# Gate products of w2 by block transposes, routing batch by batch, tables in parts and filled waits in a spectral mixture-of-experts kernel

## Chip, cores and metric

One core of one Trainium2 chip. The metric is the device time of one execution in microseconds (us); the median of three is given.

## What is computed

Three stages on x of 4 x 2496 x 256 in fp32: a spectral layer, a mixture of 8 experts with top-1 routing, and a second mixture in which every expert takes exactly a capacity of 1248 tokens, chosen greedily by logit.

```
X = rfft(x, axis=1)
Yr = Xr @ w_r - Xi @ w_i + b_r;  Yi = Xr @ w_i + Xi @ w_r + b_i
y = irfft(soft_threshold(Yr + 1j * Yi))           # lambda 0.01
logits = y @ w_gate + modality_bias[modality_id]
e = argmax(logits); g = softmax(logits)[e]
z = g * (relu(y @ w1[e]) @ w2[e])                 # experts 256 -> 1024 -> 256
logits2 = z @ moe2_w_gate                         # greedy assignment, 1248 each
out = relu(z @ moe2_w1[e2]) @ moe2_w2[e2]
```

## The kernel before

**Engines.** Every engine has its own hand-written stream, and the order of work is the order of the text, with semaphores between engines. DMAs are issued from SP's queue (SyncE) and POOL's (GpSimd); each queue issues in order and stands still at a wait.

**Spectral layer.** A length of 2496 is 39 x 64. `first_pair(p)` (L985) is a 39-point transform of a pair of columns: one fp32 matmul of 512 columns, 44 in all, 11 for each of 4 batches. SP stores the results of a batch in DRAM in three chunks (`store_stage1`, L731) and loads them again across (`load_unit`, L743), since the 64-point transform needs another layout. The loop over 40 units (L1098; 10 for each batch, 2 slots each) does `dft64_unit(u + 1)`, `mix_unit(u)` (24 fp32r matmuls in high and low parts), `idft64_unit(u - 1)`, then, by the lists `S1_STEPS` and `S3_STEPS`, first-stage pairs of the next batch and `third_step`s of the batch before. A third step (L1031) is an inverse 39-point matmul of 512 columns, four transposes of the rows of the step before, and the gate logits of the one before that. ACT and DVE copy and split between them. The tables `dft64` and `idft64` (1.3 MB each) come in with one DMA each; `idft64` is loaded on SP after all units of batch 0 (L795 to L796), and x of batch 1 is loaded between the stores of batch 0 (L792 to L794):

```python
for i in range(3):
    store_stage1(0, i)
    load_x(1, i)
load_units(0)
```

POOL's queue stores the result of every unit (L932); SP loads it for stage 3 (`load_stage3`, L756) when all of a batch is stored.

**After unit 39.** The steps of batch 3 remain, 17 with the last of batch 2 (L1113). Between them lies the product of each expert's w2 with the second gate: the second mixture's logits are taken from the hidden layer of the first (w2 @ w_gate2 stands as 8 more columns beside w2). An expert has two halves. For each, PE makes 8 fp32 transposes of 128x128 into PSUM (`w2_transpose`, L1078), DVE copies them (L1589), and PE makes 16 matmuls with 8 moving columns (`w2_gate2`, L1089). `W2_HALVES` spreads the 16 halves over the steps; four stand before the first step of batch 3. POOL loads each expert's w2 when its buffer is free (L704).

**Routing of mixture 1.** DVE alone, after the last step, on all 88 columns of 117 tokens (117x704 operations over the experts): the maximum, the choice, a scan that counts (L1594 to L1608), on PE two small matmuls for offsets (L1123), then on DVE the place of each token, the expert of each tile of 256 rows (L1638 to L1642), the expanded `iotac` (L1645), and one-hot lists in 4 pieces (L1646), which PE sums up with 88 bf16 matmuls of 184 columns (L1129). The list goes to POOL, which gathers tile 0 (L942).

**Mixture 1** is a loop of 46 tiles: per tile 48 matmuls for the hidden layer (`hidden`, L1154), 48 for the result (L1173).

**Mixture 2.** The experts' tokens are found by a search for the threshold of the logit, 4 bits in each of 8 rounds and a last one: DVE compares (L599), PE counts (`select_count`, 23 bf16 matmuls, L1192), DVE reduces (L605 to L614), PE spreads (`select_total`, L1201). For the first expert these 9 rounds stand alone (L1288); for the others they run under the matmuls of the expert before.

Of the kernel before, what the change touches and what calls it, by code (L numbers as in the profile page):

```python
# [32 lines left out]
P = 128  # L33
# [28 lines left out]
S1_STEPS = (2, 2, 2, 2, 1, 1, 1, 0, 0, 0)  # L62
S3_STEPS = (0, 0, 0, 1, 1, 2, 2, 2, 1, 2)
# [10 lines left out]
NEG = -1.6e38  # L74
LOWEST = -1.5e38
W2_HALVES = (1, 1, 1, 4, 1, 1, 1, 1, 1, 1, 1, 1, 1, 1, 0, 0, 0)
# [83 lines left out]
def first_pairs(u):  # L160

    b, q = divmod(u, SLOTS // 2)
    if b >= BATCH - 1:
        return range(0)
    at = (b + 1) * PB + sum(S1_STEPS[:q])
    return range(at, at + S1_STEPS[q])

# [11 lines left out]


def w2_halves(n):

    at = sum(W2_HALVES[:n])
    return range(at, at + W2_HALVES[n])

# [6 lines left out]
def build(nc, A, out):  # L192
# [10 lines left out]
    with ctx:  # L203
# [68 lines left out]
        w2f = carve(region_a, E * KF * D + 2 * KD * D, 2 * KF * D).rearrange("p (u k d) -> p u k d", u=2, k=KF)  # L272
# [16 lines left out]
        wg2 = sb("wg2", [P, KD, E])  # L289
# [4 lines left out]
        w2d = region_c[:, 0:KD * 512].rearrange("p (k f) -> p k f", k=KD)  # L294
        xtt = region_c[:, 5376:5376 + 2 * 4 * TP].rearrange("p (u q c) -> p u q c", u=2, q=4)

        zeros = carve(region_b, b0, 870)
        b0 += 870
# [13 lines left out]
        b0 += GC * E  # L312
        b_vin = b0 = max(b0, E * KD * F + 2880)
# [13 lines left out]
        mx = rc(GC)  # L327
        dd = rc(GC * E).rearrange("p (j e) -> p j e", e=E)
        ex = rc(GC * E).rearrange("p (j e) -> p j e", e=E)
        wq = rc(GC * E).rearrange("p (j e) -> p j e", e=E)  # L330
        cm = rc(GC)
        oh = rc(GC * E).rearrange("p (e j) -> p e j", e=E)
        onesw = rc(GC * E)
        sc = rc(GC * E).rearrange("p (e j) -> p e j", e=E)
        sprev = rc(E)
        rcnt = rc(E)
        tots = rc(E)
        cmpt = rc(E * T1)
# [3 lines left out]
        gsum = rc(GC)  # L342
# [10 lines left out]
        LB = NT * LC // 2  # L353
        c0 = max(c0, 5 * LB)
        gbuf = rc(GC)
# [20 lines left out]
        assert a1 <= RA  # L376
        iotac = carve(region_b, b_vin, P * LP // 2).bitcast(BF16).rearrange("p (r c) -> p r c", c=LP)
# [106 lines left out]
        s_d64 = sem("dft64_in")  # L484
        s_i64 = sem("idft64_in")
# [45 lines left out]
        s_wf = [sem(f"w2_to_transpose_in{u}") for u in range(2)]  # L531
        s_wt = sem("w2_transposed")
        s_wtc = sem("w2_transposed_copied")
# [187 lines left out]
        def _(sp):  # L721
# [59 lines left out]

            sp.dma_start(dft39[:, :], A["dft39"]).then_inc(s_c39, 16)
# [4 lines left out]
            sp.dma_start(region_c[:, 0:SLOTS * P], A["dft64"]).then_inc(s_d64, 16)  # L787
            sp.dma_start(ident[:, :], A["ident"]).then_inc(s_gin, 16)
            sp.dma_start(wg2[:, :, :], A["moe2_w_gate"].rearrange("(k p) e -> p k e", p=P)).then_inc(s_gin, 16)
# [64 lines left out]
            for i in range(3):  # L854
                store_rows(BATCH - 1, i)
                load_w1(1 + i)
            for e in range(4, E):
                load_w1(e)
# [3 lines left out]
            sp.wait_ge(s_gb, 1)  # L862
# [11 lines left out]
            sp.wait_ge(s_te, 1)  # L874
            load_w2(0)
# [31 lines left out]
        def _(pool):  # L907

            pool.memset(ones[:, :], 1.0).then_inc(s_ones, 1)
# [15 lines left out]
            for u in range(UN):  # L925
                b, q = divmod(u, QN)
                if u == 2 * QN:
                    load_w2f(pool, 0)
                    load_w2f(pool, 1)
# [6 lines left out]
            for e in range(2, E):  # L936
                load_w2f(pool, e)
# [43 lines left out]
        def _(pe):  # L981
# [12 lines left out]

            def dft64_unit(u):
                b, q = divmod(u, QN)
                pe.wait_ge(s_zt[q], 32 * (b + 1))
# [23 lines left out]
            def idft64_unit(u):  # L1021
                q = u % QN
                pe.wait_ge(s_y, u + 1)
# [46 lines left out]
            def w2_transpose(n):  # L1070

                e, half = divmod(n, 2)
                pe.wait_ge(s_wf[e % 2], 16 * (e // 2 + 1))
                if n:
                    pe.wait_ge(s_wtc, n)
                for k in range(KD):
                    for f in range(4):
                        last = pe.transpose(ps[:, k, f * P:(f + 1) * P],  # L1078
                                            w2f[:, e % 2, 4 * half + f, k * P:(k + 1) * P], ident[:, :])
                last.then_inc(s_wt, 1)  # L1080

            def w2_gate2(n):

                if n == 0:
                    pe.wait_ge(s_zv, PAIRS // 2)
                pe.wait_ge(s_wtc, n + 1)
                for f in range(4):
                    for k in range(KD):
                        last = pe.matmul(ps[:, 3, (4 * n + f) * E:(4 * n + f + 1) * E],  # L1089
                                         w2d[:, k, f * P:(f + 1) * P], wg2[:, k, :],  # L1090
                                         start=(k == 0), stop=(k == KD - 1))
# [774 lines left out]
```

## Time and profile before

| | us |
|---|---|
| median of 3 runs | 1783.94 |
| lowest and highest | 1776.34, 1784.36 |
| the profiled execution | 1779.8 |
| its span, first to last instruction | 1777.8 |
| PE busy | 1596.1 (90%) |
| DVE busy | 1106.5 (62%) |
| ACT, POOL busy | 677.6, 472.7 |
| mean granted clock of PE, of 2.4 GHz | 0.923 |

Times in the profile count from the first instruction. The work lies in it as follows: the first stage of batch 0 to 22.9 us, the loop over units to 325.5, third steps and w2 to 433.6, routing to 496.8, tiles to 1053.6, the first selection to 1131, the experts of mixture 2 to the end. "PE busy" is modelled: matmuls overlap, so it does not say that PE is at its peak. The granted clock is 1.00 at 2.4 GHz and 0.50 at 1.2 GHz. In rows of the chain of waits each piece is what ended last before the next one could start.

### The profile page before, as it was taken

Reading aid. Unit: us, or ns where it says so; the run is one execution under the profiler, and the core shown is the slowest. Engines: PE = TensorE matmul, PEld = TensorE weight load, DVE = VectorE, ACT = ScalarE, POOL = GpSimd, SP = SyncE. Lnnn points to the kernel's source line nnn. Section 1 sums busy time; section 2 is a strip of 40 time slices with the busy share of each in tenths; the row PEclk is TensorE's granted clock in tenths of the full one; section 3 lists DMA queues with packets and bytes.
Section 4 is the critical chain, followed back from the end, with each engine's and each line's share of the span. In section 5 each row is a group of like instructions: output and inputs, shape, how many; then the busy total and the mean of one; then the engine's idle time right before and its main releaser. Section 6 shows DMA issues by size and latency. Waiting matters only on the chain.

```text
span 1777.8 us, 35623 instructions
## 1 busy us (share of the span) xinstructions
PE 1596.1 (90%) x12748; PEld 1469.1 (83%) x12748; DVE 1106.5 (62%) x2265; ACT 677.6 (38%) x1322; POOL 472.7 (27%) x441
## 2 busy tenths in 40 slices
PE   2899999997679999999999972699999999989998
PEld 0788889886279999999999972588888897979998
DVE  1464435223666776676677666887777778686751
ACT  0223333211046676676666640223131313131331
POOL 1121211100044434434434410305050413222252
PEclk7899999776589999999999985799999999999999
DMA  8667754655034444444444420111111111212210
GB/s 228 199 191 224 234 174 118 173 169 188 25 85 142 132 124 136 136 131 125 142 130 121 141 72 29 49 49 59 49 59 51 56 59 49 67 41 75 79 59 30
DMA packets 117286, 195.51 MB, mean 110 GB/s; under 512 B 16141, under 2 KB 94478, under 8 KB 113142
## 3 DMA queue, kind: packets, MB, share of 16 engines
q1 hardware_dynamic: 96134, 142.36, 25.1%
q0 software_dynamic: 21056, 51.80, 10.6%
q8 instruction: 68, 1.11, 0.3%
q14 instruction: 28, 0.23, 0.0%
HBM read 139.92 MB, written 54.19 MB: 109 GB/s over the span
## 4 chain that ended last, share of the span: by engine, by line
PE 76%; DVE 17%; DMA 3%; issue 2%; SPq 1%; ACT 0%; POOLq 0%; POOL 0%; DVEq 0%
PE ps L1173 15%; PE ps L1154 15%; PE ps L1250 10%; PE ps L1236 6%; PE ps L1017 6%; DVE region_b L599 3%; PE ps L1213 3%; PE ps L1041 3%; PE ps L1192 2%; DVE hidden_low L1755 2%; PE ps L1089 2%; PE ps L1027 2%; PE ps L1002 2%; PE ps L991 2%; PE ps L1062 2%
## 5 line engine op out<-in xcount | busy, mean ns | idle before, releaser
L945 POOL DMA_INDIRECT region_a<-rows_mixed,rows_of_tile_now x92 | 137.8, 1498 | 377.3 <-DVE rows_of_tile_now L1680 267.7
L960 POOL DMA_INDIRECT region_b<-rows_after_moe,rows_of_expert x80 | 97.3, 1217 | 501.5 <-DVE rows_of_expert L701 479.6
L1173 PE MATMUL ps<-tile_w_high,tile_hidden_high 128*128 128x264 f32 x736 | 212.9, 289 | 0.0
L1154 PE MATMUL ps<-tile_x_high,tile_w_high 128*128 128x256 f32 x736 | 209.4, 285 | 2.0 <-issue 2.0
L1154 PE MATMUL ps<-tile_x_low,tile_w_high 128*128 128x256 f32 x736 | 209.4, 284 | 0.0
L1154 PE MATMUL ps<-tile_x_high,tile_w_low 128*128 128x256 f32 x736 | 209.3, 284 | 0.0
L1173 PE MATMUL ps<-tile_w_low,tile_hidden_high 128*128 128x264 f32 x736 | 209.0, 284 | 0.0
L1173 PE MATMUL ps<-tile_w_high,tile_hidden_low 128*128 128x264 f32 x736 | 208.8, 284 | 0.0
L1250 PE MATMUL ps<-expert_w_high,hidden_high 128*128 128x256 f32 (+1 forms) x640 | 190.5, 298 | 0.0
L1697 DVE TENSOR_TENSOR tile_w_low<-region_a,tile_w_high 128x1024 fp32r<-128x1024 f32 x92 | 114.0, 1240 | 119.3 <-ACT tile_w_high L1381 118.9
L1250 PE MATMUL ps<-expert_w_low,hidden_high 128*128 128x256 f32 (+1 forms) x640 | 184.5, 288 | 0.0
L1250 PE MATMUL ps<-expert_w_high,hidden_low 128*128 128x256 f32 (+1 forms) x640 | 184.0, 287 | 0.0
L1442 ACT ACTIVATE hidden_high<-ps 128x416 fp32r<-128x416 f32 x192 | 99.4, 518 | 195.9 <-PE ps L1236 195.9
L1236 PE MATMUL ps<-tokens_high,expert_w_high 128*128 128x416 f32 x384 | 147.5, 384 | 4.6 <-DVE tokens_low L1748 3.8
L1154 PEld LDWEIGHTS ps<-tile_x_high,tile_w_high 128*128 128x128 f32 x736 | 142.0, 193 | 2.3 <-issue 2.3
L1154 PEld LDWEIGHTS ps<-tile_x_low,tile_w_high 128*128 128x128 f32 x736 | 142.1, 193 | 0.0
L1154 PEld LDWEIGHTS ps<-tile_x_high,tile_w_low 128*128 128x128 f32 x736 | 142.0, 193 | 0.0
L1173 PEld LDWEIGHTS ps<-tile_w_high,tile_hidden_high 128*128 128x128 f32 x736 | 139.0, 189 | 0.0
L1173 PEld LDWEIGHTS ps<-tile_w_low,tile_hidden_high 128*128 128x128 f32 x736 | 138.9, 189 | 0.0
L1173 PEld LDWEIGHTS ps<-tile_w_high,tile_hidden_low 128*128 128x128 f32 x736 | 138.2, 188 | 0.0
L1236 PE MATMUL ps<-tokens_high,expert_w_low 128*128 128x416 f32 x384 | 135.1, 352 | 0.0
L1236 PE MATMUL ps<-tokens_low,expert_w_high 128*128 128x416 f32 x384 | 135.1, 352 | 0.0
(231 smaller groups left out, 3970.8 us busy)
## 6 DMA issues: line engine op xcount, KB each, us to landing
region_a<-in_moe_w SPq DMA_DIRECT2D x46, 1024.0 KB, 5.4
region_c<-in_moe_w SPq DMA_DIRECT2D x16, 1024.0 KB, 6.3
rows_after_moe<-region_a SPq DMA_DIRECT2D x46, 260.0 KB, 2.4
region_b<-stage_out SPq DMA_DIRECT2D x80, 128.0 KB, 3.0
stage_out<-region_a POOLq DMA_DIRECT2D x80, 128.0 KB, 3.4
region_a<-in_moe_w POOLq DMA_DIRECT2D x8, 1024.0 KB, 7.0
region_b<-in_moe_w SPq DMA_DIRECT2D x8, 1024.0 KB, 11.9
stage_out<-region_b SPq DMA_DIRECT2D x24, 320.0 KB
```

The costliest lines, as they stand in the source:

```text
L599: v.tensor_tensor(geb[:, 0:NT, :], bc_e(best, NTH), bc_c(at, NTH), ALU.is_ge).then_inc(s_ge, 1)
L945: pool.indirect_dma_start(xs[:, s, :], None, rows1, bass.IndirectOffsetOnAxis(ap=idx_now[:, s:s + 1], axis=0), bounds_check=TP * GC, oob_i ...
L960: pool.indirect_dma_start(xg[0:m, q, :], None, rows2, bass.IndirectOffsetOnAxis(ap=list_i[0:m, q:q + 1], axis=0), bounds_check=NT * P - 1, ...
L1017: last = pe.matmul(ps[:, 1, a * D:(a + 1) * D], lhs, w[:, r, k, :], start=(n == 0), stop=(n == len(parts) - 1))
L1041: pe.matmul(ps[0:m, 5, :], idft39[0:ZP, 0:m], vin[0:ZP, c % 2, j:j + 2, :].rearrange("p j d -> p (j d)"), start=True, stop=True).then_inc( ...
L1154: last = pe.matmul(ps[:, 1 + f // 2, f % 2 * TR:(f % 2 + 1) * TR], w[:, k, f * P:(f + 1) * P], x[:, k, :], start=(n == 0), stop=(n == len( ...
L1173: last = pe.matmul(ps[:, 5 + s, 0:DG], h[:, f, s * P:(s + 1) * P], w[:, f, :], start=(f + n == 0), stop=(f == KF - 1 and n == 2))
L1213: last = pe.matmul(ps[:, 6, 64:64 + 2 * QT], row1h[:, g % 3, :, c - lo], lst[:, :, :, c], start=(c == 0), stop=(c == NT - 1))
L1236: last = pe.matmul(ps[:, 1 + n % 3, 0:CH], w[:, kk, f * P:(f + 1) * P], x[:, kk, c * CH:(c + 1) * CH], start=(i == 0), stop=(i == len(part ...
L1250: last = pe.matmul(ps[0:m, 4 + q % 2, 0:D], h[:, f, q * P:q * P + m], w[:, f, :], start=(f + i == 0), stop=(f == KF - 1 and i == 2))
L1442: act.activation(hth[:, f, c * CH:(c + 1) * CH], ps[:, 1 + n % 3, 0:CH], ACT.Relu).then_inc(s_hh, 1)
L1697: v.tensor_tensor(w2tl[:, ks, 0:D], w2now[:, ks, :], w2th[:, ks, 0:D].bitcast(F32), ALU.subtract).then_inc(s_w2tl, 1)
```

## The change

**w2.** Halves, PE transposes and their PSUM copies go. Each expert's w2 is loaded by four DMAs of 32 partitions, with rows so placed that one DVE transpose of all 32x32 blocks (128x2048 fp32) brings the contracted dimension onto partitions. The gate's weights stand as 8 stationary blocks of 128x32 (`wg2r`, zeros but for four 32-row blocks; four DMAs on SP and a memset on POOL), and PE makes 8 accumulating fp32 matmuls with 256 moving columns for each expert. At the end ACT copies the 32 x 2048 results in 4 pieces and PE transposes 16 pieces of 32x128 (`w2_gate2_columns`). DVE's transposes stand after units 28, 31, 34 and 37 and after third steps 29, 33, 36 and 39; PE's products one unit later, before step 33, after the last step, and two behind the offsets of the routing.

**Routing.** Choice, counts and softmax weights go batch by batch; the first three batches stand between third steps inside the loop, `iotac` and some memsets at unit 10. Only base offsets and places stay at the end. The experts of tiles are computed behind the lists, so the wait for them, and SP's load of tile 0's w2 with it, comes later.

**Start.** The two tables come in three parts (slots 0 to 4, 4 to 12, 12 to 20). x of batch 1 is no longer loaded between the stores of batch 0 but between the loads of batch 0's units; its 11 pairs move by one unit (`S1_FIRST`). SP's order of the loads of w1 changes: 0, 5, 6, 7, 4, then after the seventh block transpose 1, 2, 3.

**Fills.** PE gets matmuls of the identity with itself (128 fp32 columns, result unused) in front of waits: 16 before step 33, 8 before the counts, 30 before tile 0, 24 before the rounds of the first selection, and in each of the 9 rounds 2 before and 9 after the total.

The diff, cut to its core:

```diff
-W2_HALVES = (1, 1, 1, 4, 1, 1, 1, 1, 1, 1, 1, 1, 1, 1, 0, 0, 0)
+S1_FIRST = (0, 2, 2, 2, 3, 2, 0, 0, 0, 0)
+SLOT_PARTS = ((0, 4), (4, 12), (12, SLOTS))
+ROUTE_AT = [PB * (b + 1) + 1 for b in range(BATCH)]
+W2_UNIT = (28, 31, 34, 37)
+W2_LOAD = {20: 0, 30: 1, 33: 2, 36: 3, 39: 7}
+W2_EARLY = {31: 4, 34: 5, 37: 6}
+W2_STEP = {29: 4, 33: 5, 36: 6, 39: 7}
+FILL_STAGE3 = 16
+FILL_COUNTS = 8
+FILL_TILE = 30
+FILL_KEYS = 24
+FILL_TOTAL = 2
+FILL_ROUND = 9
...
         def load_w2f(q, e):
-            if e >= 2:
-                q.wait_ge(s_wt, 2 * e - 2)
-            q.dma_start(w2f[:, e % 2, :, :], A["moe_w2"][e].rearrange("(k p) d -> p k d", p=P)
-                        ).then_inc(s_wf[e % 2], 16)
+            for i in range(4):
+                q.dma_start(w2src[e][32 * i:32 * i + 32, :].rearrange("r (k d) -> r k d", k=KF),
+                            A["moe_w2"][e].rearrange("(i k r) d -> i r k d", i=4, k=KF)[i]).then_inc(s_wf[e], 16)
...
             for i in range(3):
                 store_stage1(0, i)
-                load_x(1, i)
-            load_units(0)
-            sp.dma_start(region_c[:, SLOTS * P:2 * SLOTS * P], A["idft64"]).then_inc(s_i64, 16)
+            load_slots("dft64", dft64, s_d64, 1)
+            for i in range(3):
+                sp.wait_ge(s_zst[i], 16 * GROUPS)
+            load_unit(0, 0)
+            load_unit(0, 1)
+            load_slots("idft64", idft64, s_i64, 1)
+            load_x(1, 0)
+            load_unit(0, 2)
+            load_slots("dft64", dft64, s_d64, 2)
+            load_unit(0, 3)
+            load_x(1, 1)
+            load_slots("idft64", idft64, s_i64, 2)
+            load_unit(0, 4)
+            load_unit(0, 5)
+            load_x(1, 2)
+            for q in range(6, QN):
+                load_unit(0, q)
+            sp.wait_ge(s_gz, 1)
+            for i in range(4):
+                sp.dma_start(wg2r[32 * i:32 * i + 32, :, i * E:(i + 1) * E],
+                             A["moe2_w_gate"].rearrange("(j r) e -> r j e", r=32)).then_inc(s_gin, 16)
...
+            def fill(n, bank):
+                for _ in range(n):
+                    pe.matmul(ps[:, bank, 0:P], ident[:, :], ident[:, :], start=True, stop=True)
+
+            def w2_gate2(e):
+                if e == 0:
                     pe.wait_ge(s_zv, PAIRS // 2)
+                    pe.wait_ge(s_za, PAIRS // 2)
+                if e == len(W2_UNIT):
+                    pe.wait_ge(s_low, UN)
+                    pe.wait_ge(s_ub, UN)
+                    pe.wait_ge(s_vb, UN)
+                pe.wait_ge(s_wt, e + 1)
+                half = slice(e % 2 * D, e % 2 * D + D)
+                for j in range(D // 32):
+                    last = pe.matmul(ps[0:4 * E, (3, 4, 0, 1)[e // 2], half], wg2r[:, j, :],
+                                     w2t[e][:, j * D:(j + 1) * D], start=(j == 0), stop=(j == D // 32 - 1))
                 last.then_inc(s_wg, 1)
...
             idft64_unit(UN - 1)
-            for n, t in enumerate(third_steps(UN)):
+            for t in third_steps(UN):
+                if t == (BATCH - 1) * PB:
+                    w2_gate2(4)
+                    fill(FILL_STAGE3, 2)
                 third_step(t)
-                for half in w2_halves(n):
-                    if half:
-                        w2_gate2(half - 1)
-                    if half < 2 * E:
-                        w2_transpose(half)
-
-            pe.wait_ge(s_cnt, 1)
+
+            w2_gate2(5)
+            fill(FILL_COUNTS, 2)
+            pe.wait_ge(s_cnt, BATCH)
...
+            w2_gate2(6)
+            w2_gate2(7)
+            w2_gate2_columns()
             for g in range(LCH):
...
+            fill(FILL_TILE, 2)
             pe.wait_ge(s_route, 1)
...
+            fill(FILL_KEYS, 4)
             for r in range(ROUNDS):
                 select_count(0, r)
+                fill(FILL_TOTAL, 4)
                 select_total(0, r)
+                fill(FILL_ROUND, 4)
...
+            def w2_blocks(e):
+                v.wait_ge(s_wf[e], 64)
+                if 0 < e < len(W2_UNIT):
+                    v.wait_ge(s_wg, e)
+                if e == E - 1:
+                    v.wait_ge(s_wg, 5)
+                v.transpose(w2t[e].rearrange("p (j k r) -> p j k r", k=KF, r=32),
+                            w2src[e].rearrange("p (k j c) -> p j k c", k=KF, c=32)).then_inc(s_wt, 1)
```

## Rows read from the trace of the kernel before

**Rows 1.** Stages of the whole program; columns: us, busy per engine, clock, DMA share, GB/s.

```profile
107.00:320.00 213.00, 212.96 (x1506) 182.42 (x1505) 102.36 (x230) 73.92 (x126) 37.77 (x62) 1.00 0.61 186
328.30:330.20 1.90, 1.90 (x17) 1.40 (x15) 1.38 (x3) 0.60 (x1) 0.00 (x0) 1.00 0.81 285
341.00:366.00 25.00, 21.05 (x97) 19.84 (x97) 3.85 (x4) 0.56 (x1) 1.78 (x2) 0.50 0.72 202
433.60:445.10 11.50, 1.02 (x4) 0.92 (x4) 10.76 (x17) 1.27 (x2) 0.00 (x0) 0.50 0.88 351
445.10:459.90 14.80, 0.00 (x0) 0.00 (x0) 14.12 (x27) 2.00 (x2) 0.00 (x0) 0.50 0.24 74
460.00:489.00 29.00, 28.97 (x88) 12.63 (x88) 13.75 (x12) 0.00 (x0) 0.00 (x0) 0.50 0.00 0
1062.00:1104.00 42.00, 12.63 (x210) 10.65 (x207) 25.95 (x86) 0.00 (x0) 0.00 (x0) 0.50 0.00 1
```

**Rows 2.** Chain that ended last, start of the program; start us, us, what.

```profile
24.71 17.63 DMA stage_out<-region_b
...
55.46 7.18 DMA region_c<-in_idft
...
96.11 6.23 DMA stage_out<-region_b
```

**Rows 3.** Timeline of PE, its first 64-point transform; start us, us, then its idle time.

```profile
46.29 2.05 PE L1002 MATMUL ps<-region_c,region_b 128*128 128x128 f32 x8 [23.36 <-DMA region_b<-stage_out]
```

**Rows 4.** The same chain, one unit of the spectral loop.

```profile
107.81 2.87 PE ps L1017 x24
...
110.68 0.86 PE ps L1027 x4
...
111.55 0.89 PE ps L1002 x8
```

**Rows 5.** The same chain, end of the loop, a w2 half, last third step.

```profile
324.64 0.87 PE ps L1027 x4
...
347.65 3.58 PE ps L1089 x16
...
431.85 1.76 PE ps L1055 x8
```

**Rows 6.** Timeline, DMA issues on POOL and SP behind the loop's end.

```profile
326.44 1.20 POOL L932 DMA_DIRECT2D stage_out<-region_a  x2 [1.60 <-ACT region_a L1322]
...
332.75 1.03 SPq L769 DMA_DIRECT2D region_a<-stage_out  x3
```

**Rows 7.** Groups of DVE instructions, 433.6 to 461 us: busy us, mean ns.

```profile
L1626 DVE TENSOR_REDUCE region_c<-region_c 117x88 f32<-117x704 f32 x1 | 1.8, 1848 | 0.0
...
L1645 DVE CAST region_b<-iota 128x3072 bf16<-128x3072 f32 x1 | 1.7, 1695 | 0.0
...
L1625 DVE TENSOR_TENSOR region_c<-region_c 117x704 f32<-117x704 f32 x1 | 0.9, 892 | 0.0
```

**Rows 8.** The same chain, list, first tile, and a hidden layer in the tile loop.

```profile
459.92 29.06 PE ps L1129 x88
...
496.77 1.10 PE ps L1140 x4
...
499.83 7.98 PE ps L1154 x48
...
514.05 5.75 PE ps L1154 x48
```

**Rows 9.** Timeline of DVE and PE in selection rounds, last row in the expert loop.

```profile
1063.34 0.20 DVE L611 STREAM_TRANSPOSE region_c<-region_c 32x32 f32<-32x32 f32 x1
...
1064.20 0.18 PE L1201 MATMUL ps<-region_c 15*128 15x1 bf16 x1 [1.42 <-DVE region_c L614]
...
1066.86 1.33 PE L1192 MATMUL ps<-region_b 128*32 128x60 bf16 x23 [2.48 <-DVE region_b L599]
...
1139.05 0.77 PE ps L1192 x23
```

More of the change, by code:

```diff
@@ L164, in first_pairs @@
         return range(0)
-    at = (b + 1) * PB + sum(S1_STEPS[:q])
-    return range(at, at + S1_STEPS[q])
+    steps = S1_STEPS if b else S1_FIRST
+    at = (b + 1) * PB + sum(steps[:q])
+    return range(at, at + steps[q])
 def third_steps(u):
@@ L312, in build @@
         b0 += GC * E
+        ddb = carve(region_b, b0, JB * E).rearrange("p (j e) -> p j e", e=E)
+        b0 += JB * E
+        exb = carve(region_b, b0, JB * E).rearrange("p (j e) -> p j e", e=E)
+        b0 += JB * E
+        wqb = carve(region_b, b0, JB * E).rearrange("p (j e) -> p j e", e=E)
+        ohe = carve(region_b, b0, JB * E).rearrange("p (e j) -> p e j", e=E)
+        b0 += JB * E
+        scb = carve(region_b, b0, JB * E).rearrange("p (e j) -> p e j", e=E)
+        b0 += JB * E
+        onesw = carve(region_b, b0, JB * E)
+        b0 += JB * E
+        mxb = carve(region_b, b0, JB)
+        b0 += JB
+        cmb = carve(region_b, b0, JB)
+        b0 += JB
+        gsum = carve(region_b, b0, JB)
+        b0 += JB
+        sprev = carve(region_b, b0, E)
+        b0 += E
+        cntb = carve(region_b, b0, E)
+        b0 += E
+        rcnt = carve(region_b, b0, E)
+        b0 += E
+        gbuf = carve(region_b, b0, GC)
+        b0 += GC
+        own = carve(region_b, b0, GC)
+        b0 += GC
+        a2 = E * KF * D + 2 * KD * D + 2 * KF * D
+        oh = carve(region_a, a2, GC * E).rearrange("p (b j e) -> p b j e", b=BATCH, e=E)
+        a2 += GC * E
+        off = carve(region_a, a2, BATCH * E).rearrange("p (b e) -> p b e", e=E)
+        a2 += BATCH * E
+        assert a2 <= RA
         b_vin = b0 = max(b0, E * KD * F + 2880)
@@ L874, in _ @@
             sp.wait_ge(s_te, 1)
+            sp.wait_ge(s_wgc, 1)
             load_w2(0)
@@ L1068, in _ @@
                 first_pair(p)
[L1070 to L1080, printed above, removed]
@@ L1096, in _, with w2_gate2_columns @@
+            def w2_gate2_columns():
+                pe.wait_ge(s_g2c, E // 2)
+                for e in range(E):
+                    gate = ps[:, 3, e * KF * E:(e + 1) * KF * E].rearrange("p (i h c) -> p h i c", i=4, h=2)
+                    for h in range(2):
+                        last = pe.transpose(gate[:, h, :, :], gsum2[0:4 * E, e, h * P:(h + 1) * P], ident[0:4 * E, 0:4 * E])
+                last.then_inc(s_g2t, 1)
             dft64_unit(0)
@@ L1339, in third_copy, with batch_exp @@
                                    ps[:, 6, 0:4 * TP].rearrange("p (q c) -> p q c", q=4), ACT.Copy).then_inc(s_xtt, 1)
+            def batch_exp(b):
+                act.wait_ge(s_d, b + 1)
+                act.activation(exb[0:TP, :, :], ddb[0:TP, :, :], ACT.Exp).then_inc(s_exp, 1)
             for p in range(1, PB, 2):
@@ L1356, in _ @@
                 third_copy(t)
[L1357 to L1359 removed]
+                if t == ROUTE_AT[BATCH - 2]:
+                    batch_exp(BATCH - 2)
+            batch_exp(BATCH - 1)
+            for u in range(2):
+                act.wait_ge(s_vst[u], 32 * (QN // 2) * BATCH)
+            for n, bank in enumerate((3, 4, 0, 1)):
+                act.wait_ge(s_wg, 2 * n + 2)
+                act.activation(gsum2[0:4 * E, 2 * n:2 * n + 2, :].rearrange("p e c -> p (e c)"), ps[0:4 * E, bank, :],
+                               ACT.Copy).then_inc(s_g2c, 1)
+            act.wait_ge(s_g2t, 1)
             act.activation(w2g.rearrange("p e k c -> p (e k c)"), ps[:, 3, :], ACT.Copy).then_inc(s_wgc, 1)
@@ new lines, in route_gate, with route_step @@
+            def route_gate(b):
+                bs = slice(b * JB, (b + 1) * JB)
+                v.tensor_reduce(own[T, bs], wqb[T], AX.X, ALU.add)
+                v.wait_ge(s_exp, b + 1)
+                link(v.tensor_reduce(gsum[T], exb[T], AX.X, ALU.add))
+                link(v.tensor_scalar(gsum[T], gsum[T], 1e-9, None, ALU.add))
+                v.reciprocal(gbuf[T, bs], gsum[T]).then_inc(s_gb, 1)
+                v.wait_ge(s_gb, b + 1)
+            def route_step(t):
+                for b in range(BATCH - 1):
+                    if t == ROUTE_AT[b]:
+                        route_choice(b)
+                    if t == ROUTE_AT[b] + 1:
+                        route_count(b)
+                        route_gate(b)
```

201 lines of the change are left out of this document (108 added, 93 removed).

## Prediction

> **What bounds the kernel now.** I read the windows first [rows 1]. TensorE (PE) is busy without a gap at 2.4 GHz in the spectral loop (107 to 320 us), so there only its own work counts. Around it lie stretches where it is busy little or at half clock: 341 to 366 (84% busy, granted clock 0.50), two DVE stretches, 433.6 to 445.1 and 445.1 to 459.9, in which DVE is busy over 90% and PE nearly idle, 29 us of list matmuls at 0.50, and 42 us of selection rounds at 0.50. Then the chain of waits for the start [rows 2]: the stores of stage 1 land at 42.3 us, 17.6 us after the last issue that the chain follows, and the inverse table at 62.64. PE waits 23.36 us before its first 64-point transform [rows 3].
>
> **Start.** The input queue is in order: ahead of the last store stand x of batch 1 (2.6 MB) and the rest of `dft64` (1.05 MB of 1.31). The change puts about 3.1 MB of it behind the stores (keeping one part of each table, 0.5 MB, ahead). At 0.2 to 0.3 MB/us that is 10 to 15 us. A store in a quiet queue lands 6.2 us after its issue [rows 2], so nothing ends before 24.7 + 6.2 = 30.9. I take 31 for the 42.3 of before. The first transform started 3.9 us after the landing (46.29 [rows 3]), now 35. From there, unit 0 takes the 9.2 us that it took before (46.29 to 55.5, at half clock for the most part, without its two first-stage pairs, which came behind it and are moved), then unit 1's forward transform and mix 0.9 + 2.9 [rows 4]: the first inverse transform starts at 48.0. Before, it waited for the table until 62.68. That is 14.7, less 1.7 for two pairs that are now still to do (one is a 512-column matmul, as long as the 0.86 of two of 256 columns [rows 4]). Gain 13.0; ends 8 (inputs of batch 1 late) and 17. What is late next is x of batch 1: by the order of the queue some 2 MB after the stores, 9 us at 0.23 MB/us, wanted at 48. It fits. The gate blocks (four DMAs of 32-byte pieces) lengthen SP's queue by about 2 us ahead of the tables and of batch 1's stores; SP has shed far more.
>
> **Gate products inside the loop.** An expert costs 8 fp32 matmuls of 256 columns at 0.43 (0.86 for two [rows 4]), 3.44 us, in place of 2 halves of 8 transposes and 16 matmuls. Four experts move into the loop after units 28, 31, 34, 37, on an engine with no gap: +13.8. Lower end 13.8, as nothing is removed there; upper end 20, if DVE or the load holds each up by 1.5 us. POOL issues 4 DMAs where it issued 1; beside 1.20 us of stores per unit [rows 6] there is room, but the new load sits ahead of the next store.
>
> DVE's transpose of 128x2048 fp32 has no row of its size. 32 elements took 0.20 [rows 9], a 704-wide fp32 operation 0.89 [rows 7], so 1.03 ns an element beyond the first 32: an estimate of 2.3 us. Upper end: 64 blocks each paid like the row, 0.20, is 12.8. I take 2.3, the price per element that all wide fp32 rows show; DVE is busy 102 of 213 us in the loop [rows 1] and the result is wanted one unit later, so it is free.
> The Trainium skill (Vector Engine (DVE) Microarchitecture Reference, section 3.8) has the 32x32 transpose pipelined at one element per cycle and lane; by that the sum would be the one made here, and by the 0.20 per block the last rival below.
>
> Routing per batch puts about 4.5 us of small DVE operations and one Exp into steps of batches 1 to 3 of the third stage, four times, three of them in the loop: under DVE's and ACT's idle half. The 1.7 us expansion [rows 7] goes to unit 10, free. The loop's end moves from 325.5 [rows 5] to 325.5 - 13.0 + 13.8 = 326.3.
>
> **From the loop's end to the last third step.** Before: 325.5 to 433.6, 108.1 us [rows 5]. It holds 17 steps and 16 halves; four halves take 25 us at half clock [rows 1], and of each 3.58 is its 16 gate matmuls alone [rows 5]. Now: 4 steps at 1.91 [rows 1] 7.6, gate product 3.4, fills 16 x 0.22 (128-column fp32: 0.89 for four [rows 4]) 3.5, together 14.6. Is the input there? It needs the last vector copy, POOL's issue (1.20 from 326.44), a landing, and SP's three loads, issued at 332.75 [rows 6], 7.2 us after the loop's end; with the landing some 12 to 16. So the fill stands where the wait is, and I take 15.5. Then 11 full steps at 1.91, 21.0; two last ones, paced by ACT's copy, 3; 2 for chunk 2 of the input, which can be loaded only after four steps; none for DVE's blocks (1.7 per 2.3 us spare, one each third step). Sum 41.5, gain 66.6. Ends 38 and 55.
>
> **Routing to the end of tile 0's hidden layer.** Before: 433.6 to 507.8 [rows 8], 74.2 us. Now, from the last step T: DVE has a quarter of the tokens. A 704-wide operation falls from 0.89 to about 0.38, and those that read across, 1.85 [rows 7], are avoided or quartered. Choice 2.2, count 1.8: counts at T + 4. PE's product and 8 fills end at T + 5.2, offsets at T + 5.9; DVE's remaining chain, 14.8 before [rows 1], loses 1.9 (a reduce that reads across, an add and the small ones that follow them), 1.8 (the expansion with its memset, put in unit 10) and 1.5 (the tiles' experts, put behind the list), and needs about 5 to the list and 4.7 for the first piece: T + 16. PE meanwhile does experts 6 and 7 (6.9), waits for ACT, and 16 small transposes (1.8): T + 15. Then the list: before 29.06 for 88, 0.33 each at half clock [rows 8]. I take the first quarter at full clock and the rest, whose DVE part (4.7) would leave PE idle, at half: T + 20.7 + 3 x 7.27 = T + 42.5. Ends: all at full and DVE-bound, T + 33.6; all at half, T + 45. Then 30 fills. The first tile's 48 matmuls took 7.98 against 5.75 later [rows 8], so some 4.6 us passed at half level: 11 fills at 0.43 and 19 at 0.22, 8.8, where 7.8 is waited (488.98 to 496.77). T + 51.3. Then 2.5 to the hidden layer (3.06 before, transposes at full clock) and 5.76: T + 59.6. Gain 14.6; ends 25 and 5.
>
> **Selection rounds.** Nine rounds; a count took 1.33 at half clock and takes 0.77 at full [rows 9]: 8 x 0.56 = 4.5, less 0.8 of smaller waits not shortened: 3.7. The fill after a total is 9 x 0.22 = 2.0 in a gap of 2.48, that before it 0.44 in 1.42 [rows 9]. Ends: gain 5, loss 12 (below).
>
> **Sum.** -13.0 + 13.8 - 66.6 - 14.6 - 3.7 = -84.1, against the profiled execution's 1779.8 (span 1777.8 and 2.0 around it): **1696**. The median of three runs is 4 us above that execution. About 0.5% is what a measurement of this kernel can tell from no change. The expert loops (508 on) are not touched.
>
> **Rivals.**
> A: bytes bound the transition. From the loop's end to T the queues carry batch 3's input 2.6 MB, rows out 3.4, w2 2.1, w1 3.1 and more: 11 MB. The stretch 341 to 366 moved 202 GB/s at 0.72 share, 433.6 to 445.1 351 [rows 1]: 31 to 55 us. For it: before these hid under w2 work. Against: w1 is not wanted until later. Price up to 13: 1709. Chance 0.17.
> B: the third steps themselves fall to 1.2 GHz. Before the w2 work they ran at 1.00 [rows 1], but that was straight out of the loop; between halves the level moved. 11 steps at twice 1.91 are +21: 1717. The Trainium skill (TensorE: Matmul & The Clock Gate, Part 4) has it that the full clock doesn't engage for transposes; by that rule this case would come, as each step has four. Chance 0.10.
> C: the fills don't hold the level in the rounds. Nine fills at 0.43 are 3.9 in a gap of 2.48: the count comes 1.4 later, 8 times, +11, and the gain of 3.7 is gone: 1711. For it: beside the fills a round has little work for PE. Against: with them PE is busy 3.4 of 5 us, and dense. 0.10.
> D: the list runs at full level all through: 10 less, 1686. For: it starts from dense work. Against: 29 us of it never raised the level [rows 1]. 0.09.
> E, slower: the block transposes are paid per block. At 0.28 per block (0.20 [rows 9] and what an operation costs around it) an expert takes 17.9 on DVE, 15.6 over my estimate, 8 times, 125 us; the loop hides one unit's slack, about 4.4, four times, and the wait for batch 3's input 4. That is +103: 1799. It decides from about 0.27 a block. No wide row is priced so. 0.01.
> My forecast 0.51; other mishaps 0.02.
>
> **Range.** Forecast's own terms, their ends not all at once: 1682 to 1712. The cases above reach to 1717; with A in its upper part 1720. I give 1681 to 1720. Faster by over 0.5%: all but E and a part of the mishaps, 0.97; within 0.5% 0.01; slower by over 0.5% 0.02.
>
> **What would show it.** First 64-point transform at about 35 us, loop's end near 326; PE's last third step near 368 with granted clock 1.00 over the steps; the block transposes 2.2 to 2.4 us each; list matmuls 0.17 us at first, then 0.33; transposes of tile 0 near 419 and its hidden layer in 5.8 us; counts of 0.8 us in the rounds and PEclk 1.00 there. It is wrong if DVE's blocks take over 4 us, if PE waits for batch 3's chunks over 5 us, if the clock in the steps is below 0.9, or if the loop's units 28 to 39 have gaps over 3 us.

## The result and the profile after

The changed kernel takes 1763.98 us (median of four runs, 1761.63 to 1764.46); beside it the kernel before took 1784.15 (1776.34 to 1787.87). The ratio is 0.989, with a 95% interval of 0.9856 to 0.9924: 20 us faster, 1.1%. The forecast was 84 us faster, 1696 within 1681 to 1720. The direction held and the size did not: three quarters of the gain went missing. The profiled execution took 1763.64 us (span 1761.8, mean granted clock 0.941).

I read it in the order of the forecast's steps. First the windows, cut at the stage borders (columns as in [rows 1]: us, busy time and instructions of PE, PEld, DVE, ACT and POOL, granted clock, DMA share, GB/s):

```profile
92.00:108.00 16.00, 0.96 (x5) 0.87 (x5) 1.11 (x2) 0.60 (x1) 1.18 (x2) 0.62 0.68 234
108.00:113.00 5.00, 5.00 (x25) 5.00 (x25) 1.09 (x3) 0.60 (x1) 0.00 (x0) 0.50 0.65 199
113.00:285.00 172.00, 172.00 (x1180) 143.18 (x1179) 88.66 (x201) 59.07 (x101) 32.89 (x56) 1.00 0.63 191
285.00:297.00 12.00, 4.96 (x18) 2.51 (x17) 5.00 (x7) 0.60 (x1) 2.40 (x5) 0.73 0.94 196
297.00:355.00 58.00, 52.20 (x352) 41.96 (x351) 27.72 (x64) 14.36 (x25) 16.60 (x28) 0.94 0.64 149
...
378.00:425.00 47.00, 45.41 (x179) 32.03 (x178) 15.55 (x42) 14.69 (x27) 0.00 (x0) 0.51 0.60 203
425.00:440.00 15.00, 14.13 (x80) 8.25 (x78) 11.86 (x34) 1.59 (x4) 0.00 (x0) 0.93 0.54 213
440.90:470.00 29.10, 29.08 (x90) 13.28 (x91) 15.20 (x16) 2.00 (x2) 0.00 (x0) 0.50 0.11 37
```

Two holes now stand in what was a spectral loop without a gap [rows 1], at 92 to 107 us and at 285 to 297, and the third steps (378 to 425) run at half clock although PE is busy 45.4 of 47 us.

**The start.** Chain that ended last, from the last store of stage 1 on (start us, us, what), and, from its later part, the last store of batch 1:

```profile
23.84 7.50 DMA stage_out<-region_b
...
94.43 9.07 DMA stage_out<-region_b
```

Timeline of PE, the first 64-point transform of unit 0 and the first of unit 10 (which opens batch 1):

```profile
35.02 2.04 PE L1075 MATMUL ps<-region_c,region_b 128*128 128x128 f32 x8 [12.92 <-DMA region_b<-stage_out]
...
107.13 2.07 PE L1075 MATMUL ps<-region_c,region_b 128*128 128x128 f32 x8 [15.04 <-DMA region_b<-stage_out]
```

Up to here the forecast is met: stores down at 31.34 (31), first transform at 35.02 (35), against 46.29 [rows 3]. But unit 10 waits 15 us for batch 1's intermediate and starts at 107.13; before it started at 106.65. The 13 us were handed back in one piece. SP's queue says why (DMA issues: start us, us, line, count):

```profile
44.96 11.16 SPq L783 DMA_DIRECT2D region_b<-stage_out  x8
56.17 4.95 SPq L854 DMA_DIRECT2D region_b<-in_moe_w_gate  x4
...
68.04 7.36 SPq L872 DMA_DIRECT2D region_b<-in_moe_modality_id  x14
...
78.43 1.03 SPq L774 DMA_DIRECT2D stage_out<-region_b  x3
...
92.23 2.77 SPq L774 DMA_DIRECT2D stage_out<-region_b  x3
```

SP issues without a pause from 45 us on: eight reloads, four gate blocks, nine small tables, modality rows. Only then, at 78.43, come the first of batch 1's stores, 7.6 us later than in the kernel before (70.82 there). Between the first store and the last, at 92.23, SP spends 10.4 us on six loads of x. Before, the last store was issued at 95.41, and unit 10 waited 2.69 us for it; with PE now ahead of SP, the same store sets the same time.

**The gate products in the loop.** The same chain, around the first of them that waits:

```profile
279.25 1.73 POOL region_a L744 x3
280.98 10.07 DMA region_a<-in_moe_w
...
291.08 2.32 DVE region_a L1659
...
293.44 5.57 PE ps L1161 x16
```

The w2 matrix is asked for one unit ahead (POOL, L744), lands 10.07 us after its issue, and DVE's block transpose (L1659) and PE's product (L1161) stand in line behind it. The waits of DVE in 260 to 375 us (line waited for: us in total, times, longest), and PE's second wait of this kind:

```profile
DVE region_a L1659 <- DMA region_a<-in_moe_w: 18.2, 2, 10.0
```

```profile
348.16 5.52 PE L1161 MATMUL ps<-region_a,region_b 128*32 128x256 f32 x16 [5.80 <-DVE region_a L1659]
```

PE loses 7.04 and 5.80 us in two of four experts. The loop's last inverse transform ends at about 360.2, where 326.3 was forecast (timeline of PE; the third step behind it starts at 360.24):

```profile
359.37 1.04 PE L1101 MATMUL ps<-region_a,region_c 128*128 128x256 f32 x4
```
The block transpose itself takes 2.30 us each time, as costed.

**The third steps.** The chain from the last store of the loop on:

```profile
359.70 2.07 POOL region_a L744 x4
...
362.61 7.28 DMA stage_out<-region_a
...
370.64 7.00 DMA region_a<-stage_out
377.68 1.12 PE ps L1115 x2
...
413.60 1.71 PE ps L1115 x2
```

Timeline of PE at the border:

```profile
372.28 3.84 PE L1147 MATMUL ps<-ident 128*128 128x128 f32 x32
377.68 1.12 PE L1115 MATMUL ps<-region_a,idft 120*117 120x512 f32 x2 [1.56 <-DMA region_a<-stage_out]
```

The sixteen fills (32 passes) end 1.56 us before the data lands. The first of the eleven steps starts at full level and falls to half inside it; each of the ten behind it takes 3.7 us. The last third step ends at 422.96.

**Routing and list.** The list starts at 440.92, 18.0 after that: 8.0 are PE's gate product, fills and counts, and the rest is a chain of small DVE operations from 431.03 to 440.88; it takes 29.06 us for 88 matmuls, all of it at clock 0.50, as in [rows 8]. Tile 0's hidden layer starts at 481.25 and takes 5.76 us where it took 7.98 [rows 8]. With the same 30 fills it took 7.5 in numbers 1, 2, 5 and 10 below, so they don't hold the level in every execution.

**Rounds.** Timeline of PE, the first two rounds:

```profile
1041.56 1.33 PE L1275 MATMUL ps<-region_b 128*32 128x60 bf16 x23 [2.52 <-DVE region_b L636]
...
1044.43 4.12 PE L1147 MATMUL ps<-ident 128*128 128x128 f32 x18
1048.47 0.82 PE L1275 MATMUL ps<-region_b 128*32 128x60 bf16 x23
```

The first count is still at half clock and its fills are too, so the second count starts 6.91 us after the first, where the later ones start 4.70 apart; from the second on a count takes 0.8, as costed. The stage gains 1.6 us.

**Where the 68 us are.** In profiled executions the end of tile 0's hidden layer lies at 487.0; forecast 427.4. The 59.6 us between are 33.9 at the loop's end, 21.2 from there to the last third step (62.7 for 41.5), 4.4 from there on (64.0 for 59.6). The rounds miss 2. The rest, 5.5, lies in a stage whose code is the same in both: from its first matmul to the span's end the selected experts took 643.7 us before and 649.2 after. These are the windows over 643 us of it, of before and of after:

```profile
1134.00:1777.00 643.00, 598.38 (x5190) 552.69 (x5186) 456.21 (x1114) 184.64 (x387) 169.90 (x153) 0.98 0.17 55
```

```profile
1112.60:1755.60 643.00, 603.93 (x5188) 557.65 (x5186) 456.13 (x1114) 184.77 (x387) 169.06 (x153) 0.97 0.17 55
```

The same instructions, 5.5 us more of PE busy time and a mean clock lower by one hundredth. Over all fourteen traces of this study that stage takes 643.7 to 649.5 us. The thirteen with the change lie at 644.3 to 649.5 (645.6 and 645.8 in two of the experiments), and the one trace of the kernel before is the shortest. So I take the 5.5 us for scatter that comes with the granted clock; that they are not owed to the change is likely but not shown.

### The profile page after: what moved, and what is told of

It reads as the page before. It is cut to its first block, busy times and chain, and to the rows that moved or that the text cites. A ratio compares the mean times of both kernels' runs of the same rounds, so it can differ in the third digit from the quotient of the medians.

```text
span 1761.8 us, 35931 instructions
## 1 busy us (share of the span) xinstructions
PE 1631.5 (93%) x12862; PEld 1480.5 (84%) x12862; DVE 1111.0 (63%) x2316; ACT 680.6 (39%) x1329; POOL 481.2 (27%) x466
## 4 chain that ended last, share of the span: by engine, by line
PE 72%; DVE 16%; DMA 4%; SPq 4%; issue 2%; POOL 1%; ACT 0%; POOLq 0%; DVEq 0%
PE ps L1256 15%; PE ps L1237 15%; PE ps L1333 11%; PE ps L1319 7%; PE ps L1090 5%; PE ps L1296 3%; DVE region_b L636 3%; PE ps L1115 2%; PE ps L1275 2%; DVE hidden_low L1902 2%; PE ps L1058 2%; PE ps L1211 2%; PE ps L1136 2%; PE ps L1075 1%; PE ps L1129 1%
## 6 DMA issues: line engine op xcount, KB each, us to landing
region_b<-in_moe_w SPq DMA_DIRECT2D x8, 1024.0 KB, 10.4
```

## Experiments

Each starts from the changed kernel. The theory was three separate losses: SP's queue before unit 10, w2 asked for too late in the loop, half clock in the third steps. Ratios are to the kernel before, on the same chip. Timed ones have four runs.

**1. Batch 1's stores ahead of the small tables.**

```diff
+            store_stage1(1, 0)
+            load_x(2, 0)
...
-            for name, dst in (("idft39", idft39), ("before", before), ("fold", fold),
+            store_stage1(1, 1)
+            load_x(2, 1)
+            for name, dst in small[:4]:
...
+            store_stage1(1, 2)
+            load_x(2, 2)
+            for name, dst in small[4:]:
...
+            load_units(1)
```

With it DVE's bias table moves from unit 9 to unit 12, as the modality rows now come later.

> The changed kernel with SP's order mended: batch 1's three stores, batch 2's x and batch 1's loads are issued between the small tables instead of behind all of them (DVE's bias table moves from unit 9 to unit 12). Theory (the start's gain was given back because SP's queue, busy with 35 small DMAs from 56 to 78 us, stored batch 1 late): PE's idle stretch of 15 us before unit 10 shrinks to under 5, its first matmuls run at 2.4 GHz, and the execution is 10 to 15 us shorter than the changed kernel's 1764, about 1751. Rival (bytes bound that stretch whatever the order): unit 10 still starts at 104 us or later, and the time stays within 3 us of 1764.

Measured: 1750.76 us (1749.24 to 1751.51), ratio 0.9817 (0.9786 to 0.9849), 13 less than the changed kernel. PE's first transform of unit 10:

```profile
94.59 1.16 PE L1085 MATMUL ps<-region_c,region_b 128*128 128x128 f32 x8 [1.56 <-DMA region_b<-stage_out]
```

and SP's issues of the stores of batch 1, first and last:

```profile
59.86 1.04 SPq L774 DMA_DIRECT2D stage_out<-region_b  x3
...
81.01 1.37 SPq L774 DMA_DIRECT2D stage_out<-region_b  x3
```

The stores come 18.6 and 11.2 us earlier, unit 10 12.5 us earlier, and its wait falls from 15.04 to 1.56. The theory holds: order in the queue, not bytes, held unit 10.

**2. w2 loads one unit earlier.**

```diff
-W2_LOAD = {20: 0, 30: 1, 33: 2, 36: 3, 39: 7}
+W2_LOAD = {20: 0, 29: 1, 32: 2, 35: 3, 39: 7}
```

> The changed kernel with the loads of w2 of experts 1, 2 and 3 issued by POOL one unit earlier (29, 32, 35 for 30, 33, 36). Theory (DVE's block transposes wait for a load that is issued too late, and PE for them: 7.0 and 5.8 us in the loop): both waits go, the loop from unit 10 to its end shortens by 10 to 13 us, about 1752. Rival (the load is slow because two of them and x share the queues, so that an earlier issue lands hardly earlier): the waits shrink by less than half, at most 5 us.

Measured: 1746.00 (1743.57 to 1747.88), ratio 0.9789 (0.9756 to 0.9821), 18 less. DVE's waits in the same stretch as above:

```profile
DVE region_a L1659 <- DMA region_a<-in_moe_w: 0.9, 1, 0.9
```

18.2 us of waiting became 0.9, and PE no longer waits for DVE's blocks. It gives more than the 12.8 us of PE's own gaps, because behind each gap the product ran at half level (5.57 us where it takes 3.57).

**3. A longer fill ahead of step 33, and 4. fills inside the steps.** Number 3 closes the gap of 1.56 us; number 4 leaves a gap (2.65 us in its own trace) and puts three fills behind each step.

```diff
-FILL_STAGE3 = 16
+FILL_STAGE3 = 26
```

> The changed kernel with 26 fills for 16 before third step 33, so that PE has no idle gap in front of it (1.56 us before). Theory (the third steps alone don't hold the full clock, gap or not): the steps from 33 on still take 3.7 us each after the first few, granted clock 0.5 to 0.6, and the time is within 3 us of 1764. Rival (the gap made the clock fall, and steps without a gap keep it): the steps take 1.9 us, clock near 1.00, and the time is 18 to 20 us less, about 1745.

```diff
                 third_step(t)
+                if (BATCH - 1) * PB <= t < PAIRS:
+                    fill(3, 2)
```

> The changed kernel with 3 fills behind each third step of batch 3 (11 steps). Theory (the steps' own work is too thin for the full clock, more fp32 matmuls hold it): a step takes 1.9 + 0.65 = 2.6 us at clock 1.00 instead of 3.7, 12 us less over the 11 steps, about 1752. Rival (the clock stays at half whatever is added, or the steps are paced by something else): a step takes 3.7 + 1.3 = 5.0 us at half clock, 14 us more, about 1778.

Measured, 3: 1746.83 (1742.39 to 1762.82), ratio 0.9828 (0.9772 to 0.9884), 17 less; one of its four runs, at 1762.82, lay where the changed kernel lies, and its mean granted clock was 0.944 against 0.955 to 0.957 in the other three (0.940 to 0.943 in the changed kernel). Windows of its profiled execution, fills, steps, last steps:

```profile
371.00:378.00 7.00, 7.00 (x57) 6.27 (x55) 0.00 (x0) 0.00 (x0) 0.00 (x0) 1.00 0.91 280
378.00:400.00 22.00, 20.86 (x140) 13.40 (x139) 13.08 (x33) 11.34 (x21) 0.00 (x0) 1.00 0.76 254
400.00:420.00 20.00, 18.46 (x101) 11.09 (x100) 11.49 (x40) 4.10 (x8) 0.00 (x0) 0.91 0.90 341
```

Measured, 4: 1754.76 (1750.96 to 1755.47), ratio 0.9838 (0.9804 to 0.9872), 9 less. The fills bring the level up within the second step; from the third on a step runs at the full one:

```profile
383.02 1.50 PE L1147 MATMUL ps<-ident 128*128 128x128 f32 x6
384.32 1.91 PE L1115 MATMUL ps<-region_a,idft 120*117 120x512 f32 x2
...
387.49 0.84 PE L1147 MATMUL ps<-ident 128*128 128x128 f32 x6
388.16 1.02 PE L1115 MATMUL ps<-region_a,idft 120*117 120x512 f32 x2
```

My theory was that the steps' own thin work cannot hold the full level. Number 3 decides against it: with no gap ahead, the same steps run at 1.00. What they did not do is raise it once lost: 41 us of them in the changed kernel stayed at 0.50. So the rival is right: a gap ahead of these steps loses the level, and number 4 repairs the damage at the price of the fills.

The gap alone does not decide it. In number 1 PE waits as long, 1.56 us, ahead of unit 10, and the unit's dense work from 94.5 to 105 us runs at 1.00, as it did before behind a wait of 2.69. Ahead of tile 0's hidden layer 2.26 us did no harm in number 3 (464 to 470 us at 1.00), while 1.88 us did in number 10 (482 to 489.5 at 0.77). What decides between such cases no run here shows.

Number 3 also has ten more fills running into the steps; the gap and this dense work were not told apart.

The Trainium skill (TensorE: Matmul & The Clock Gate, Part 4) has it that the full clock doesn't engage for transposes. The trace agrees only in part: steps with four transposes each did not raise the clock from 0.50, but in number 3 they ran 22 us at 1.00. A step has other matmuls beside its transposes, so neither run tries the rule by itself.

**5. Numbers 1, 2 and 3 together**, with 28 fills instead of 26.

> The changed kernel with all three mendings: SP's order of q1, the earlier w2 loads of q2, and 28 fills before step 33. Theory (three separate losses behind one another on PE's path): they add up, 13 + 18 + 17 = 48 us off 1764, about 1716, with the loop's end near 329 us and the last third step near 371. Rival (they share a cause, DMA bandwidth around batch 3's input, so that an earlier loop only waits longer there): under 35 us off, above 1729.

Measured: **1715.44** (1711.12 to 1719.12), ratio 0.9608 (0.9586 to 0.9631). 13, 18 and 17 make 48, and 48.5 came. It beats both kernels, the changed one by 2.8%. Its windows over batch 1's start, the loop's end, the third steps and the list:

```profile
96.00:108.00 12.00, 12.00 (x87) 10.81 (x86) 7.69 (x18) 3.37 (x6) 2.80 (x5) 1.00 0.76 218
270.00:329.00 59.00, 59.00 (x408) 48.35 (x408) 33.09 (x75) 16.61 (x29) 21.14 (x37) 1.00 0.76 182
347.50:376.70 29.20, 26.48 (x177) 17.59 (x177) 13.43 (x35) 13.55 (x24) 0.00 (x0) 0.98 0.80 265
395.40:424.40 29.00, 29.00 (x89) 13.15 (x90) 15.15 (x16) 2.01 (x2) 0.00 (x0) 0.51 0.11 37
```

No hole in the loop, clock 0.98 in the steps; the list is as before.

**6. and 9. Fills inside the list.** Number 6: one fill after every fourth list matmul, to raise the level. Number 9: ten fills ahead of the list and one after every second matmul, to hold it (its edit is shown; number 6 has `c % 4` and not the ten).

```diff
+            fill(10, 2)
             for g in range(LCH):
...
+                    if c % 2 == 0:
+                        fill(1, 2)
```

> The changed kernel with one fill behind every fourth matmul of the list sum (24 fills over 88 matmuls). Theory (the list's matmuls are slow, 0.33 us, because the clock is at half, which fp32 fills lift): the level goes to 1.00 within the list, a matmul takes 0.17, DVE becomes the pace, and the list takes 20 to 24 us instead of 29, time 5 to 9 us less, about 1757. Rival (the matmuls are slow for another reason, their strided reads, or the clock stays down): the list takes 29 + 24 x 0.22 to 0.43 = 34 to 39 us, time 5 to 10 us more, about 1772.

> The changed kernel with 10 fills right before the list sum (in PE's 1.1 us of waiting for DVE's first piece, so that the full level is carried into it) and one fill after every second list matmul (44 more). It asks what a list matmul takes at 2.4 GHz, which no run has shown. Theory now (its 0.33 us is not the clock's, but that of its operands' strides): it takes 0.30 or more at full level too, and the list about 29 + 44 x 0.22 = 39 us. Rival (the forecast's: it halves with the clock): 0.17 to 0.20 at full level, and with the fills 24 us for the list.

Measured: 6: 1774.91 (1772.42 to 1775.62), ratio 0.9945 (0.9925 to 0.9966), 11 more than the changed kernel; the list stayed at 0.50 and paid for the fills. 9: 1774.96 (one run). Here the level was held, and that is what matters. A window and the timeline within it:

```profile
450.00:460.00 10.00, 10.00 (x48) 6.81 (x47) 4.62 (x4) 0.00 (x0) 0.00 (x0) 1.00 0.01 2
```

```profile
454.52 0.82 PE L1212 MATMUL ps<-region_c,region_a 117*128 117x184 bf16 x2
455.16 0.40 PE L1147 MATMUL ps<-ident 128*128 128x128 f32 x2
455.40 0.82 PE L1212 MATMUL ps<-region_c,region_a 117*128 117x184 bf16 x2
```

Two list matmuls and a fill recur every 0.88 us at clock 1.00; less the fill's 0.24, a list matmul takes 0.32. At clock 0.50 it took 0.33 (29.06 for 88). These matmuls don't follow the clock. What paces them instead no run here shows; that stays open.

**7. All fills out, and 12. the same in number 5.**

```diff
-FILL_STAGE3 = 16
-FILL_COUNTS = 8
-FILL_TILE = 30
-FILL_KEYS = 24
-FILL_TOTAL = 2
-FILL_ROUND = 9
+FILL_STAGE3 = 0
...
```

> The changed kernel without any of its fills. Theory (as it stands they bring little, since the 16 before step 33 end before the input is there and the clock falls anyway): only the first tile (2 us) and the selection rounds (1 us) lose, about 1767. Rival (they carry much of the gain that was measured): over 1774.

> The three mendings' order and loads (q5), but no fill anywhere. Theory (with the other losses gone the fills earn what they were meant to): the third steps fall to half clock (+18), the first tile and the rounds lose 3 to 4: about 1737. Rival (the clock holds by itself once the loop runs straight into the steps): under 1722.

Measured: 7: 1765.22 (1764.19 to 1766.34), ratio 0.9898 (0.9878 to 0.9917). In the changed kernel all its fills together are worth about 1 us, no more than two such sets of runs can tell apart. 12: 1733.82 (1731.29 to 1740.79), ratio 0.9729 (0.9684 to 0.9774): beside number 5 they are worth 18 us, nearly all of it the third steps. The 16 fills that end short of the wait before step 33 are worth next to nothing.

**8. More fills ahead of the rounds.**

```diff
-FILL_KEYS = 24
+FILL_KEYS = 36
```

> The changed kernel with 36 fills for 24 before the selection's first count, so that the 2.3 us of idle time between the last fill and the count go. Theory (in that gap the clock falls, and with it the first round goes slowly, its nine fills at half level pushing the second count back by 1.6 us): the first interval between counts takes 4.7 us like the others instead of 7.0, the time is 2 to 3 us less, about 1761.5; too little to tell in the time, so the interval decides. Rival (the first round is slow for another reason): the interval stays near 7.0.

Measured: 1761.64 (1759.57 to 1762.49), ratio 0.9877 (0.9858 to 0.9896), 2 less. Timeline of PE:

```profile
1033.31 8.20 PE L1147 MATMUL ps<-ident 128*128 128x128 f32 x72
1041.44 0.83 PE L1275 MATMUL ps<-region_b 128*32 128x60 bf16 x23
```

Without the gap of 2.5 us the first count runs at the full level, as it does in number 3 for the steps: the same mechanism at a second place. Alone its 2 us are at the edge of what such a comparison can tell; the rows carry it.

**10. The start in the old order.** Undone: tables in parts, and the first-stage pairs moved.

```diff
-S1_FIRST = (0, 2, 2, 2, 3, 2, 0, 0, 0, 0)
+S1_FIRST = S1_STEPS
...
-            load_slots("dft64", dft64, s_d64, 0)
-            load_slots("idft64", idft64, s_i64, 0)
+            for i in range(3):
+                load_slots("dft64", dft64, s_d64, i)
```

> The changed kernel with the start as before: whole tables (three parts in a row), batch 1's x between the stores of batch 0, batch 0's units all together, the old order of first-stage pairs. Theory (the start's 11 us are given back in full at the first transform of batch 1, since SP's queue sets when that is): unit 10 starts within 2 us of 107 and the time is 1764 within 3. Rival (the change of the start brings part of the gain): 5 or more us slower, over 1769.

Measured: 1760.08 (1759.18 to 1761.43), ratio 0.9865 (0.9827 to 0.9904). The first transform is back at 46.88 us, unit 10 starts at 107.49 behind a wait of 4.13 us (107.13 and 15.04 in the changed kernel), and the whole is 4 us less, with intervals of the ratio that overlap (0.9827 to 0.9904 and 0.9856 to 0.9924). So as the kernel stands the new start is worth nothing. Whether its gain reaches the end behind number 1's order was not tried: number 1 with the old start was not run.

**11. The last w2 load behind the loop's last store**, in number 5, with 20 fills, and with number 8's 36 fills ahead of the rounds.

```diff
-W2_LOAD = {20: 0, 29: 1, 32: 2, 35: 3, 39: 7}
+W2_LOAD = {20: 0, 29: 1, 32: 2, 35: 3}
-FILL_STAGE3 = 28
+FILL_STAGE3 = 20
...
-FILL_KEYS = 24
+FILL_KEYS = 36
...
+            pool.wait_ge(s_wt, len(W2_UNIT))
+            load_w2f(pool, E - 1)
```

> The three mendings together (q5), with POOL's load of expert 7's w2 put behind the last unit's store, 20 fills for 28 before step 33, and 36 for 24 before the selection's first count. Theory (POOL's last store waited for the issue of that load and its bytes, and batch 3's input with it): the input of step 33 lands 2 to 4 us earlier, the step starts at 15.6 us behind the loop's end for 18.4, and with the 2 us of the rounds the time is about 1711. Rival (the input is late for the bytes of others, x rows and w1): step 33 waits as long as before, PE idles ahead of it, the steps run at half clock, about 1730.

Measured: 1736.99 (1731.58 to 1739.14), ratio 0.9735 (0.9691 to 0.9778), 22 worse than number 5. Chain, from the last store on, and PE at step 33:

```profile
332.05 7.12 DMA stage_out<-region_a
...
339.93 11.60 DMA region_a<-stage_out
```

```profile
351.57 1.20 PE L1127 MATMUL ps<-region_a,idft 120*117 120x512 f32 x1 [4.39 <-DMA region_a<-stage_out]
```

I had hoped the store would land sooner with nothing ahead of it in POOL's queue, and that 20 fills would then do. The reload was indeed issued sooner: 8.7 us after the loop's end (339.23), where number 5 has 10.0 (339.30 behind 329.27). But from its last issue it took 11.60 us, for 7.00 in the changed kernel, and step 33 starts 21.0 us after the loop's end for 18.3. PE waits 4.39 and the steps fall to half clock. So the rival's outcome came: POOL's order was worth 1.3 us, and the reload's landing cost more. That it lands late because the w2 matrix (1 MB, issued at 332.64) now shares the queues with it fits the rows, but the load's place and the number of fills were changed at once, and the bytes were not tried by themselves.

## Why the forecast was wrong, step by step

- **Start, -13.0: wrong.** The rows up to 49 us came near the forecast (first transform 35.02, first inverse transform 49.06 for 48.0). The stores' 31.34 for 31 is in part luck: the 6.2 us that I took for a quiet queue [rows 2] fell in a stretch with a DMA share of 0.78 (96.1 to 102.4 us), and in the changed kernel the store was issued 0.9 us earlier and took 7.50. The step that failed is what is late next. I named x of batch 1, and of the queue that "SP has shed far more". I followed its bytes and not its instructions up to batch 1's stores, which stand behind 30 small loads, most of 0.3 to 0.6 us, and the gate blocks, 4.95 us where I had put 2. That this order held unit 10 is shown by number 1 (12.5 us earlier) and number 10 (107.49 with the old start, 107.13 with the new). A saving ahead of a fixed point in another engine's queue ended at that point, and the idle 15 us cost another 3 at half clock (108 to 113).
- **Gate products in the loop, +13.8: the engines' time right, the wait wrong.** The blocks took 2.30 and the product 3.57, for 2.3 and 3.44.
  The Trainium skill (Vector Engine (DVE) Microarchitecture Reference, section 3.8), by which such a transpose goes one element per cycle and lane and not by the block, agrees with the 2.30 us.
  "Room" on POOL was the wrong question: the load took 10.07 us to land once and 13.95 the other time, and about one unit of 4.6 was given. I had no term for the load's landing beyond an upper end of 1.5 us an expert, and it cost 18 in all (number 2), most of it in two experts.
- **Loop's end to last third step, 41.5: the clock wrong.** The wait was right within 2 us (17.4 for 15.5). It was my fill that failed: I set 14.6 us of work against a wait of 15.5 and gave the 0.9 us left over no price in clock. It was 1.56, and it cost 17 us, half clock from inside the first step on (numbers 3 and 5). That is rival B's outcome and nearly its price, by another cause than its own. A step also takes 2.15 us at full clock, not the 1.91 of one window [rows 1], 2.6 in all. DVE's blocks cost nothing there, as forecast: in number 5 PE waits 1.1 us for DVE in all thirteen steps.
- **Routing to hidden layer, 59.6: nearly right,** 64.0. The list starts 2.0 late. The other 2.6 of the 4.4 are the list: its first quarter at 0.17 a matmul does not exist, at either level (number 9). Rival D rested on the same mistake.
- **Rounds, -3.7: sign right, size 1.6.** The first round's gap of 2.5 us behind the fills had no place in it (number 8).
- **The forecast's own signs.** Two of them came: a clock below 0.9 in the steps (0.51), and gaps over 3 us in units 28 to 39 (7.04 and 5.80).
- **Rivals A and C did not come.** The steps at full clock took 29 us with 265 GB/s in the queues. From the second round on, fills and counts held 1.00. E is out: 2.30 us each.

With the three losses mended (number 5), 19 us to the forecast remain. In its profiled execution (1719.1, 23 above 1696) they are: the loop's end 3.0 late (329.27), the wait 2.8, the steps 3.2, routing and list 7.0 (1.7 of them tile 0's hidden layer, 7.47 us long), the rounds 2, and 5.6 of the last stage's scatter (649.3 for 643.7). These are read from rows, not tried one by one.

## What to carry to other kernels

A gain ahead of a wait is a gain only if what ends the next wait moves too: follow the issuing engine's queue by instructions, small ones included, to the next thing that the fast engine needs. Ask for a load by its landing time in traffic (here 10 to 14 us for 1 MB), not by when its engine has room. Make fill work reach past the landing where thin work follows; short of it by 1.6 us it was worth nothing here, while ten fills too many cost 2.2 us at most, by an estimate from their 0.22 each.

## What was not expected of the hardware

- A gap of 1.56 us ahead of thin work cost the full clock for the 41 us that followed; without it the same work held 1.00 (numbers 3 and 5), mostly: one run of four in number 3 seems to have lost it, by its time and its mean clock of 0.944. Ahead of dense work a gap of 1.56 us left the level at 1.00 (number 1), and gaps of 1.88 and 2.26 us went either way (numbers 10 and 3).
- The steps that held the level in number 3 did not raise it in the changed kernel. With three fills behind each it rose within two steps (number 4).
- A bf16 matmul of 117x184 took 0.33 us at clock 0.50 and 0.32 at 1.00.
- An issue on SP takes 0.4 to 0.6 us by itself, but eight reloads took 11.16 us at 45 us, shortly after a stretch (35 to 48 us) whose DMA share in the windows is 1.03, and three loads of x 5.80 at 79.5 us. The same kinds of issue took 0.6 each at 41 us (four reloads in 2.53). Issuing is not free of the traffic, it seems; that was not tried by itself.
